# Value means from the windows on chip, three edits joined with it, in a sparse attention and mixture-of-experts kernel

## The edit

Four edits together. (1) The means of the values are made for each pair from the windows already on chip, with eight calls of `average`; the load `vN` and its buffer are gone. (2) The masks of the keys are shared between GpSimd and VectorE. (3) The early weight loads are spread as (0, 1, 1, 1, 1, 2, 4, 4) pieces over the pairs, the other 10 follow attention, and expert 3's weights wait for the first two gathers. (4) The expert tile is no longer interleaved with the tile before it: the up product is split in two halves of columns in two banks, each with its own ReLU, and both down products of a tile follow in the same tile; each expert has one loop over its tiles, and `experts_done` comes at the end of an expert's own tiles.

```diff
-MEANS_AT = {1: 0, 4: 1, 9: 2, 15: 3}
+EARLY = (0, 1, 1, 1, 1, 2, 4, 4)
+PIECEW, PIECEC = 54, 22
+MEANS_AT = {1: 0, 3: 1, 6: 2, 9: 3, 12: 4, 15: 5, 18: 6, 20: 7}
...
@@ SyncE
-            load_vn(0)
...
-                if pair in (0, 1, 3):
-                    sp.wait_ge(vsum_mm, (pair + 1) // 2 + 1)
-                    load_vn((pair + 1) // 2 + 1)
-                for n in range(2 * pair, 2 * pair + 2):
+                for n in range(sum(EARLY[0:pair]), sum(EARLY[0:pair + 1])):
                     load_early(n)
-                if pair >= PAIRS - 2:
-                    for k in range(2 * (pair - PAIRS + 2), 2 * (pair - PAIRS + 3)):
-                        load_w1(2, k)
...
-            for k in range(UNITS):
-                load_w2(2, k)
+            for n in range(sum(EARLY), 6 * UNITS):
+                load_early(n)
+
+            for par in range(2):
+                sp.wait_ge(xg_in[par], 16)
...
             load_expert(3)
@@ GpSimd
+            mask_first()
             spread_windows(0, (1,))
+            mask_second()
+            spread_means(0)
             spread_windows(1)
-            spread_means(0)
             spread_sums(1)
@@ ScalarE
-            def take_means(m):
-                act.wait_ge(vsum_mm, m + 1)
-                if m:
-                    act.wait_ge(v_ready, 2 * m)
-                s.activation(vsum[WINDOW:KEYS, :], bank[6][WINDOW:KEYS, 0:2 * VPAIR], ACT.Copy).then_inc(vsum_done, 1)
+            def take_means(pair):
+                act.wait_ge(vsum_mm, pair + 1)
+                if pair >= 2:
+                    act.wait_ge(v_ready, pair - 1)
+                for head in range(2):
+                    at = pair % 2 * VPAIR + head * VCOL
+                    ins = s.activation(vsum[WINDOW:KEYS, at:at + VCOL], bank[6][head * TS:head * TS + NBLK, 0:VCOL], ACT.Copy)
+                ins.then_inc(vsum_done, 1)
...
-            with act.Fori(0, number - 1) as n:
+            with act.Fori(0, number) as n:
                 first_half()
                 copy_rows()
-
+                second_half()
                 take_parts()
-                second_half()
@@ VectorE
-            def hidden():
-                take(dve, up_done)
-                v.tensor_scalar_max(h_sb[:, :], bank[0][:, 0:HGRP], 0.0).then_inc(h_set, 1)
+            def hidden(done, units, ready):
+
+                take(dve, done)
+                v.tensor_scalar_max(h_sb[:, units * P:(units + 1) * P], bank[(0, 7)[units]][:, 0:P], 0.0).then_inc(ready, 1)
@@ TensorE
-            def average(m):
-
-                pe.wait_ge(vn_in, 16 * m + 16)
-                pe.wait_ge(vsum_done, m)
-                for t in range(QT):
-                    at = POOLC - WINDOW - 4 * t
-                    last = mm(bank[6][QB:KEYS, 0:2 * VPAIR], pool_mat[:, at + QB:at + KEYS], v_nat[:, t, :], start=(t == 0), stop=(t == QT - 1))
+            def average(pair):
+
+                if pair == 0:
+                    pe.wait_ge(piece_done, 3)
+                else:
+                    pe.wait_ge(vsum_done, pair)
+                pe.wait_ge(v_in[pair % 3], 16 * (pair // 3) + 16)
+                for b in range(QBLOCKS):
+                    at = PIECEC - 2 * b
+                    for g in range(2):
+                        last = mm(bank[6][g * TS:(g + 1) * TS, 0:VCOL], piece_mat[0:WINDOW, at:at + TS],
+                                  v_sb[0:WINDOW, pair % 3, b, g * VCOL:(g + 1) * VCOL], start=(b == 0), stop=(b == QBLOCKS - 1), skip_group_check=True)
                 last.then_inc(vsum_mm, 1)
...
             def up(e):
 
-                for c in range(DC):
-                    for g in range(GROUPS):
-                        at = c * FF + g * HGRP
-                        last = mm(bank[0][g * TS:(g + 1) * TS, 0:HGRP], xT[:, c * TS:(c + 1) * TS], w_f[e % SLOTS][:, at:at + HGRP],
-                                  start=(c == 0), stop=(c == DC - 1), skip_group_check=True)
-                last.then_inc(up_done, 1)
+                for part, done in enumerate((up_first, up_second)):
+                    for c in range(DC):
+                        for g in range(GROUPS):
+                            at = c * FF + g * HGRP + part * P
+                            last = mm(bank[(0, 7)[part]][g * TS:(g + 1) * TS, 0:P], xT[:, c * TS:(c + 1) * TS], w_f[e % SLOTS][:, at:at + P],
+                                      start=(c == 0), stop=(c == DC - 1), skip_group_check=True)
+                    last.then_inc(done, 1)
...
-            def tile(e, before):
-
+            def tile(e):
 
                 take(pe, xT_set)
                 up(e)
-                if before is not None:
-                    add_parts()
-                    take(pe, hT_first)
-                    down(before, 0)
-                take(pe, h_set)
+                take(pe, h_first)
                 nc.tensor.transpose(bank[2][:, 0:P], h_sb[:, 0:P], ident[:, :]).then_inc(htr_first, 1)
...
                 transpose_rows()
-                if before is not None:
-                    down(before, 1)
+                take(pe, h_second)
+                nc.tensor.transpose(bank[3][:, 0:P], h_sb[:, P:2 * P], ident[:, :]).then_inc(htr_second, 1)
+                add_parts()
+                take(pe, hT_first)
+                down(e, 0)
+                take(pe, hT_second)
+                down(e, 1)
...
             for e in range(EXP):
                 pe.wait_ge(w1_in[e % SLOTS], 64 * fills(e))
...
                 pe.wait_ge(w2_in[e % SLOTS], 64 * fills(e))
-                with pe.If(more[e] > 0):
-                    with pe.Fori(0, more[e]) as k:
-                        tile(e, e)
...
+                with pe.Fori(0, number[e]) as k:
+                    tile(e)
+
+                mm(bank[7][0:TS, 2 * P:2 * P + 1], ident[:, 0:TS], ident[:, 0:1], start=True, stop=True).then_inc(experts_done, 1)
```

More of the change, by code:

```diff
@@ L48 @@
 HALF_MAX = 28
-EXTRA_BITS = 6
+NUMBER_BITS = 6
 ROUND = 1.5 * 2.0 ** 23 * TS
@@ L60, with sparse_attention_moe_kernel @@
 WGS = (DC - 1) * (EXP + 1) + LW
-def sparse_attention_moe_kernel(nc, qT, kT, vW, vN, wgs, w1, w2, w_in, w_out, out):
+def sparse_attention_moe_kernel(nc, qT, kT, vW, wgs, w1, w2, w_in, w_out, out):
     x_rows = nc.dram_tensor("x_rows", (TOK, DM), F32, kind="Internal").ap()
@@ L105, in sparse_attention_moe_kernel @@
     tiles = sb("tiles", [1, 1], I32)
-    extra = sb("extra", [1, 2], I32)
+    numbers = sb("numbers", [1, 2], I32)
     half_c = sb("half_c", [P, 1], F32)
@@ L109, in sparse_attention_moe_kernel @@
     exp_ahead = sb("exp_ahead", [P, 1], F32)
-    pool_mat = sb("pool_mat", [P, POOLW], F32)
+    piece_mat = sb("piece_mat", [P, PIECEW], F32)
     idx_all = sb("idx_all", [P, NT], U32)
@@ L175, in sparse_attention_moe_kernel @@
     tiles_f = sb("tiles_f", [1, 1], F32, a)
-    extra_f = sb("extra_f", [1, EXP], F32, a)
+    number_f = sb("number_f", [1, EXP], F32, a)
     pack_t = sb("pack_t", [1, EXP], F32, a)
@@ L203, in sparse_attention_moe_kernel @@
     pool_step = sem("pool_step")
-    pool_mat_done = sem("pool_mat_done")
+    piece_done = sem("piece_done")
     groups_done = sem("groups_done")
@@ L217, in sparse_attention_moe_kernel @@
     k_in = [sem(f"k_in{i}") for i in range(2)]
-    vn_in = sem("vn_in")
+    k_banded = sem("k_banded")
     k_masked = sem("k_masked")
@@ L264, in sparse_attention_moe_kernel @@
     xT_set = sem("xT_set")
-    up_done = sem("up_done")
-    h_set = sem("h_set")
+    up_first, up_second = sem("up_first"), sem("up_second")
+    h_first, h_second = sem("h_first"), sem("h_second")
     htr_first, htr_second = sem("htr_first"), sem("htr_second")
@@ L494, in spread_sums, with mask, mask_first, mask_second @@
                 pool.wait_ge(k_ready, pair + 1)
+            def mask(rows, par, head, half):
+                return g.tensor_copy(k_sb[rows, par, head, :].rearrange("p (b n) -> p b n", n=KEYS),
+                                     band[rows, half, :].unsqueeze(1).to_broadcast([HD, QBLOCKS, KEYS]))
+            def mask_first():
+                mask(slice(HD, P), 0, 0, 1).then_inc(k_banded, 1)
+            def mask_second():
+                step(mask(slice(HD, P), 1, 0, 1))
+                mask(slice(0, HD), 1, 1, 0).then_inc(k_banded, 1)
+                pool.wait_ge(k_banded, 2)
             def spread_means(pair):
-                pool.wait_ge(vsum_done, pair // 2 + 1)
+                pool.wait_ge(vsum_done, pair + 1)
                 if pair >= 3:
@@ L557, in _ @@
                 gather(par)
-            scatter(0)
-            gather(1)
             pool.wait_ge(counts_done, 1)
             half = half_tiles(pool)
-            with pool.Fori(0, half - 2) as i:
-                for par in (1, 0):
+            with pool.Fori(0, half - 1) as i:
+                for par in range(2):
                     scatter(par)
                     gather(1 - par)
-            for par in (1, 0, 1):
+            for par in range(2):
                 scatter(par)
@@ L657, in second_half @@
```

(89 more changed lines are left out.)

15 lines of the change are left out of this document (1 added, 14 removed).

## The computation

```python
# attention: each query sees keys nearer than 16 and, of each block of 32, one summary
k_sum = k.reshape(B, H, nb, 32, D).max(axis=3)
v_sum = v.reshape(B, H, nb, 32, D).mean(axis=3)
scores_l = where(|i - j| < 16, scale * q @ k.T, -1e9)
scores_s = scale * q @ k_sum.T + log(32)
a = softmax(concat([scores_l, scores_s]))
x = a @ concat([v, v_sum])                     # -> (1536, 512)
# experts
live = x @ w_skip > 0
e = argmax(x[live] @ w_gate); gate = softmax(...)[e]
x[live] += gate * (relu(x[live] @ w1[e]) @ w2[e])    # 512 -> 1024 -> 512
# dense pair
h = x @ w_in                                    # 512 -> 2048
g = where(h >= 1, h, where(h <= -1, 0, (h + 1) ** 2 / 4))
out = g @ w_out
```

## The kernel as it stood

| | |
|---|---|
| time, median of 3 runs (range) | 499.78 us (492.06 to 502.89) |
| profiled execution: its own time / its span | 496.93 us / 495.2 us |
| mean granted TensorE clock | 0.976 |
| TensorE busy | 458.2 us (93%) |
| VectorE / ScalarE / GpSimd busy | 223.7 / 191.2 / 84.7 us |
| DMA | 68.03 MB, mean 137 GB/s |
| last score matmuls of attention start | 90.0 us |
| first tile's ReLU / last tile's ReLU start (18 tiles) | 120.1 us / 195.9 us |
| chain: last scatter to the row table issued | 205.3 us |

### One profiled run, no edit

How to read it: one execution, slowest core, us unless ns; L and a number is a source line. 1 busy time by engine, 2 the same in 40 slices (tenths; PEclk the granted TensorE clock), 3 DMA queues, 4 the chain that set the end, 5 groups by cost and what they waited for, 6 DMA issues and landing times.

```text
span 495.2 us, 10109 instructions
## 1 busy us (share of the span) xinstructions
PE 458.2 (93%) x3693; PEld 346.2 (70%) x3693; DVE 223.7 (45%) x531; ACT 191.2 (39%) x411; POOL 84.7 (17%) x135
## 2 busy tenths in 40 slices
PE   7699879866999998689999999999999999999995
PEld 6577667664444444488888888888888888888884
DVE  6566768661222222425565555443324544333332
ACT  8354544400322222425544554443424344333332
POOL 2943534211344443200000000000000000000000
PEclk9899998978999999989999999999999999999999
DMA  8999995899949189290000000300000001000002
GB/s 244 313 326 276 309 318 168 324 379 399 338 143 350 39 313 387 55 412 19 1 1 2 22 22 0 127 0 0 0 21 21 0 17 68 0 0 0 0 0 85
DMA packets 30768, 68.03 MB, mean 137 GB/s; under 512 B 3416, under 2 KB 9568, under 8 KB 30736
## 3 DMA queue, kind: packets, MB, share of 16 engines
q1 hardware_dynamic: 29104, 65.29, 38.6%
q0 software_dynamic: 1344, 1.76, 1.1%
q10 hardware_dynamic: 288, 0.52, 0.3%
HBM read 60.83 MB, written 7.73 MB: 138 GB/s over the span
## 4 chain that ended last, share of the span: by engine, by line
PE 56%; DMA 1%; DVE 0%; issue 0%; ACT 0%; DVEq 0%; POOLq 0%; SPq 0%
PE bank L1302 9%; PE bank L1303 9%; PE bank L1324 9%; PE bank L1304 9%; PE bank L1325 9%; PE bank L1323 9%; PE bank L1286 1%; DMA xrow<-x_rows 1%; PE bank L1019 1%; DMA x_rows<-y_out,sidx 0%; DVE x_sb L978 0%; DVE stage L989 0%; ACT x_sb L686 0%; DVEq L317 0%; POOLq L317 0%
## 5 line engine op out<-in xcount | busy, mean ns | idle before, releaser
L1302 PE MATMUL bank<-x_sb,w_r 128*128 (+1 forms) x192 | 75.8, 395 | 0.7 <-DVE x_sb L978 0.7
L1323 PE MATMUL bank<-w_r,ghi 128*128 128x512 f32 x192 | 76.3, 398 | 0.0
L1303 PE MATMUL bank<-x_sb,w_r 128*128 (+1 forms) x192 | 75.8, 395 | 0.0
L1324 PE MATMUL bank<-w_r,ghi 128*128 128x512 f32 x192 | 75.8, 395 | 0.0
L1304 PE MATMUL bank<-x_sb,w_r 128*128 (+1 forms) x192 | 75.8, 395 | 0.0
L1325 PE MATMUL bank<-w_r,glo 128*128 128x512 f32 x192 | 75.7, 394 | 0.0
L998 DVE TENSOR_TENSOR act_g<-act_g,clipped 128x512 f32<-128x512 f32 x48 | 33.2, 693 | 77.7 <-ACT clipped L704 77.7
L703 ACT ACTIVATE act_g<-bank,minus_c 128x512 f32<-128x512 f32 x48 | 33.1, 689 | 87.9 <-DVE clipped L996 87.9
L1000 DVE TENSOR_TENSOR glo<-act_g,ghi 128x512 fp32r<-128x512 f32 x48 | 33.3, 693 | 34.9 <-ACT ghi L707 34.9
L996 DVE TENSOR_SCALAR clipped<-bank 128x512 f32<-128x512 f32 x48 | 33.0, 687 | 27.4 <-PE bank L1304 27.4
L707 ACT ACTIVATE ghi<-act_g 128x512 fp32r<-128x512 f32 x48 | 30.4, 633 | 37.7 <-DVE act_g L998 22.8
(11 more groups left out here) (171 smaller groups left out, 584.1 us busy)
## 6 DMA issues: line engine op xcount, KB each, us to landing
w_f<-w SPq DMA_DIRECT2D x64, 512.0 KB, 10.8
v_sb<-vW SPq DMA_DIRECT2D x8, 585.0 KB, 9.3
w_f<-w_in SPq DMA_DIRECT2D x8, 512.0 KB, 11.9
w_f<-w_out SPq DMA_DIRECT2D x8, 512.0 KB, 12.4
k_raw<-kT SPq DMA_DIRECT2D x8, 400.0 KB, 9.3
v_nat<-vN SPq DMA_DIRECT2D x4, 780.0 KB, 9.5
q_sb<-qT SPq DMA_DIRECT2D x16, 192.0 KB, 10.1
x_rows<-x_pair SPq DMA_DIRECT2D x8, 384.0 KB, 7.6
```

The source lines that it names most:

```text
L1302: mm(bank[f % 2][:, :], hi, x_hi, start=(c == 0), stop=False)
L1303: mm(bank[f % 2][:, :], hi, x_lo, start=False, stop=False)
L1323: mm(bank[4 + i][:, :], hi, w_hi, start=(f == 0), stop=False)
L1324: mm(bank[4 + i][:, :], hi, w_lo, start=False, stop=False)
```

## Forecast, written ahead of the run

Attention was taken as bound by TensorE with the loads, the expert stage by TensorE alone. Terms -7 -3 +6 -2 gave about -6 us in the trace, rather -10 from 499.8 with the clock: 490 us, range 479 to 503.

## Timing with the edit

Run time went up by 0.69%.

| | before | changed |
|---|---|---|
| median of 42 runs (range) | 499.29 us (490.18 to 508.31) | 497.61 us (494.35 to 502.39) |
| ratio of the times, with 95% interval | 1 | 1.0069 [1.0047, 1.0091] |
| profiled execution: its own time / its span | 496.93 / 495.2 us | 496.36 / 494.6 us |

By the ratio the kernel became 0.7% slower, about 3.5 us; by the medians of all runs it became 0.3% faster. The ratio counts only the runs within 1.5% of each kernel's fastest, and these are 41 of the 42 of the changed kernel but 15 of the 42 of the kernel before. So the direction depends on how one counts; that the kernel stayed within 1% of where it was, where 490 us had been forecast, does not. What did change is the scatter: the times lie within 8 us of each other in place of 18 us.

The account below looks back on a forecast made before the run.

Parts of the forecast that it names:

- clock at the head of the expert stage: Start of the expert stage: avoiding the clock's losses there turns about -6 us in the trace into rather -10.
- less traffic removes the starvation and the slow clock behind it, and attention ends 5 to 9 us earlier: Attention: 3.1 MB fewer loads remove most starvation and slow clock; with the means counted against it, 5 to 9 us earlier.
- The wait of 6.9 us: Attention: one wait of 6.9 us for a key load starves the chain; less traffic should remove it.
- the slow clock: Attention: granted clock falls to 0.69 and 0.63 behind the starvation; avoiding it saves about 4 us.
- The means: Attention, TensorE: 48 matmuls of 382 ns, about 10 us, become 384 narrow ones, about 14 us.
- The serial tile: Expert stage: exposed half ReLU, about 0.3 us, and weight loads, up to 0.2 us, lose 4 to 8 us over 18 tiles.
- slots freed earlier: Expert stage: slots come free a tile earlier, giving back 1 to 2 us.
- The first gather: First gather: no longer shares the DMA engines with expert 3's weights, saving 2 to 3 us, an estimate.

## Review

### Why the forecast of 490 us was wrong

**The main cause of the measured outcome: attention gained about 2 us where 7 us were forecast, and the new expert tile took 6 us in its stage, as forecast.** What the forecast had summed up, and what the two traces show (the last row maximum is VectorE's last reduction over scores and marks the end of attention; the hidden transposes are those behind a tile's ReLU, and mark the tiles):

| term | forecast, us | between the two traces, us |
|---|---|---|
| attention, up to the last row maximum (90.3 to 88.7) | -7 | -1.6 |
| from there to the first hidden transpose (30.4 to 30.2) | -3 | -0.2 |
| 18 expert tiles (76.0 to 82.0) | +6 | +6.0 |
| from the last hidden transpose to the last scatter (8.6 to 6.5) | -2 | -2.1 |
| clock at the head of the expert stage | about -4 | none |

Up to the last scatter the changed kernel is 2.0 us late (207.3 against 205.3 us); the rest of the span, the dense pair, which no edit touches, was 2.6 us shorter in this execution. Repeated runs on one chip say the same of two edits: with the weight loads spread alone the kernel took 495.0 us against 498.7 us (ratio 0.9938), with the new tile alone 500.8 us (1.0070), and with the spread and the new tile together but the old means and masks, on another chip, the ratio was 1.0003. They cancel.

**The step that failed: "less traffic removes the starvation and the slow clock behind it, and attention ends 5 to 9 us earlier".** It had counted 6.9 us for a wait for keys and 4 us for the slow clock, less 4 us for the means. Attention ended 1.6 us earlier in the two traces, and 2.0 us earlier in the mean of the five traces without the second load of the values (88.0 us) against the five with it (90.0 us).

- The wait of 6.9 us was put at 70 us. It is at the start of the kernel, and the stall at 70 us was smaller. The lines of the trace of before:

```profile
13.03 2.61 POOL L478 COPY k_sb<-k_raw 64x768 f32<-64x768 f32 x4 [6.93 <-DMA k_raw<-kT]
...
69.18 0.95 DVE L746 TENSOR_REDUCE ksum<-k_raw 128x24 f32<-128x768 f32 x1 [1.45 <-DMA k_raw<-kT]
69.26 2.63 POOL L478 COPY k_sb<-k_raw 64x768 f32<-64x768 f32 x4 [8.20 <-issue]
...
72.96 1.87 PE L1047 MATMUL bank<-k_sb,q_sb 128*64 128x120 f32 x16 [3.07 <-issue]
```

- A line of the list of waits has no time of day. At 69 us GpSimd's row names no releaser, but VectorE starts at the same moment and waited for the keys, so a late key load did start the stall, as forecast. TensorE lost 3.1 us to it, not 6.9. With the slow clock, the three score steps from 67.36 to 80.55 us took 13.2 us, where undisturbed ones take 2.5 us each: 5.7 us in all, against the 11 us counted.
- The stall is not a cost of every execution. The kernel before with only the new tile, with the same attention code, kept the upper level of the clock (2.4 GHz) between 70 and 80 us and still had its last row maximum at 90.5 us: it had waited 2.2 and 2.8 us for the second load of the values between 9 and 28 us, which cost the kernel before 0.6 and 0.3 us.
- Where the stall went, other work came. At the score step of 68.50 us the changed kernel was 4.5 us ahead (72.96 us before); three steps on, at 82.17 us, it was 1.4 us ahead (83.54 us before). Between them stand two calls of `average`, 1.8 us each, and two waits of TensorE for probabilities that ScalarE copies, 1.1 and 1.5 us.

**The means: right on TensorE, with some luck.** About 10 us were forecast before and 14 after; the steps show 11 and 14 to 15 us. But 48 matmuls of 382 ns are 18 us if they do not overlap, and 384 at 0.69 us for each 16 are 17 us: the two figures came out, the working given for them does not lead there. GpSimd does the copies in the order of its program, and the means of a pair now stand before the keys of the next: it waited 4.6 us for means from 17.7 us on, then spread keys for which TensorE waited 1.9 us. With the keys of two pairs put before the means, the waits for keys left TensorE's list, waits for values took their place, and the median went from 497.6 to 497.1 us: this order is not what the gain was lost to. Beside the old tile the new means and masks did cost: 502.2 us with them against 495.0 us without, on one chip with the loads spread in both. Beside the new tile no cost is seen (497.6 us with them, 497.9 without, though on different sets of runs).

**The serial tile: right in size between the two traces.** About 6 us were forecast for 18 tiles. The tile went from 4.28 to 4.80 us, the stage from 76.0 to 82.0 us, because the second half's ReLU is exposed: 0.98 in place of 0.48 us between up and down product. The 1 to 2 us that were to come back through slots freed earlier came back elsewhere: from the last hidden transpose to the issue of the last scatter it is 6.5 us (200.8 to 207.3) in place of 8.6 (196.7 to 205.3), since no down product is left over. But 76.0 us is the shortest stage that any trace with the old tile shows: the other five lie between 76.5 and 83.5 us, and the four with the new one between 82.0 and 83.3 us. So the new tile costs up to 6 us against a good execution of the old one and nothing against a bad one, which fits the narrower scatter of the changed kernel.

**The tile's price depends on what stands beside it.** In the kernel before it cost 0.70%. In the changed kernel, putting the old tile back made it slower, 502.2 us: the old tile ran at 4.28 us again, but TensorE stopped inside groups of matmuls, and two tiles took 8.2 and 6.3 us. Each expert has its own unlooped copy of a tile there, followed by a loop. Two runs bear on what these pauses are. With only the means changed, pauses of 1.7 and 3.0 us stood in a stage of 83.1 us; with the last expert's weights and the dense pair's first weights not loaded beside it, the stage was 76.5 us and the longest such pause 0.2 us. And 168 matmuls in a branch never taken, in the kernel before, went with pauses of 2.3 and 1.3 us and a stage of 81.4 us. Each is one execution, and the stage of the old tile also differs where nothing was changed, so that the pauses depend on the weight loads or on where the code lies is suggested, not shown. Loads of TensorE's own code that queue with the weights would behave so; the trace lists such transfers (23 packets with 0.38 MB in the kernel before) but does not tie one to a pause. The Trainium skill, page "Runtime: NRT & Kernel Launch", section "Instruction fetch mechanics", says that code comes in blocks of 16 KiB by the sequencer's own DMA queue and that a crossing is "mostly hidden". The packet size agrees (0.38 MB in 23 packets is 16.5 KB each); whether the cost is hidden here, no run shows. The changed kernel, whose tiles are all in loops, had no pause of this kind after 116 us, though one of 1.1 us in attention, at 43.9 us.

**The first gather: little gain.** It was to save 2 to 3 us once expert 3's weights waited for it. VectorE's longest wait for gathered rows was 6.1 us before and 6.5 us after, and from the last row maximum to the first hidden transpose it took 30.4 us before and 30.2 after. Over the other traces it is 27.8 to 30.4 us with the weights held back and 29.0 to 31.6 us without, leaving out the kernel with the skipped branch.

**The clock at the head of the expert stage** was counted as another gain of about 4 us. It did not come: between 115 and 120 us the granted clock was 0.66 before and 0.55 after, and the first up product took 3.6 us in both where later ones take 1.9 us.

What stays open: what the pauses inside groups of matmuls are, and why the new means cost 7 us beside the old tile, of which the traces show 1.8 us in attention, 1.6 us between attention and the first hidden transpose and 3.6 us in the expert stage, while beside the new one no cost is seen.

### What to carry to other kernels

Before a wait from a summary is priced, find it in the timeline: the list of waits says how long, not when, and a stall in one execution need not be a cost of every one. Where executions of the kernel before scatter by several per cent, a ratio depends on which runs it counts, and two ratios may be subtracted only if they share their runs; compare kernels that ran together, and groups of traces. Edits do not add up by themselves: the new means cost 7 us beside one expert tile, and no cost was seen beside the other. In a long unlooped kernel, look in the list of waits for matmuls that waited for "issue" inside a group: they come from outside the edit and can be larger than the effect that is looked for.

### What the runs showed of the hardware

- Code that never runs is not free: 168 matmuls in a branch not taken made the kernel 2.5% slower (513.24 against 500.65 us), and 5.2 us passed between the rows being ready and TensorE's first matmul behind the branch, 0.15 us without it.
- TensorE stopped for 1.3 to 3.0 us in the middle of a group of matmuls, in stages with unlooped tiles. Weights came in at 387 to 393 GB/s through four of these pauses (1.3, 1.7, 2.3 and 2.4 us); two others (3.0 and 1.6 us) went on while the traffic had fallen to 10 and 36 GB/s. In the one execution with the DMA engines nearly idle (19 GB/s) the longest was 0.2 us.
- With every tile in a loop the expert stage took 82.0 to 83.3 us in four traces, and 76.0 to 83.5 us in six traces with unlooped copies, though a steady tile of these takes 4.28 in place of 4.80 us.
- GpSimd took 1.4 to 2.1 us for a broadcast copy of the mask to 64x1440 values that VectorE did in 0.84 to 0.91 us, so sharing the masks gave GpSimd 4.9 us of work and took 2.8 us from VectorE.
